# Splitting the first MLP weights by blocks of columns over more slots, with the row sums' addition on VectorE

**Profile.** One profiled execution on the slowest core, in us unless ns is written; L12 is line 12 of the kernel. 1 busy time (PEld: TensorE's weight loads), 2 busy tenths in 40 slices (PEclk: granted clock), 3 DMA queues, 4 the chain that ended last, 5 costly groups with the idle time before them and its releaser, 6 DMA issues.

```text
span 1186.0 us, 24913 instructions
## 1 busy us (share of the span) xinstructions
PE 1109.4 (94%) x7703; PEld 873.5 (74%) x7703; DVE 902.7 (76%) x3309; ACT 733.7 (62%) x1833; POOL 634.6 (54%) x864
## 2 busy tenths in 40 slices
PE   4666799999999999999999999999999999999997
PEld 2344587787678778768877876888977888888886
DVE  5999999879998988998987999893168655536341
ACT  5666686677678668767856876874453444535331
POOL 4999877657776666777766677673000111111211
PEclk9876899999999999999999999999999999999999
DMA  8310011110001111000112000000071365326301
GB/s 268 79 44 10 7 26 26 26 46 10 7 16 39 26 41 34 7 8 22 38 28 52 17 7 7 29 2 2 18 280 36 119 233 201 125 92 227 138 29 42
DMA packets 80362, 73.07 MB, mean 62 GB/s; under 512 B 60454, under 2 KB 60454, under 8 KB 79728
## 3 DMA queue, kind: packets, MB, share of 16 engines
q1 hardware_dynamic: 74064, 56.11, 15.2%
q0 software_dynamic: 3520, 10.75, 2.7%
q10 hardware_dynamic: 2656, 4.74, 1.1%
HBM read 62.14 MB, written 10.22 MB: 61 GB/s over the span
## 4 chain that ended last, share of the span: by engine, by line
PE 81%; POOL 6%; DVE 4%; ACT 4%; issue 4%; DMA 0%; SPq 0%; ACTq 0%; DVEq 0%; POOLq 0%
PE mlp L698 22%; PE mlp L689 16%; PE pv_ps L667 6%; PE sc L638 5%; PE tp L647 4%; PE tp L834 4%; PE tp L835 3%; PE tp L838 3%; PE sc L807 3%; PE sc L816 3%; PE sc L808 3%; DVE top L1203 2%; POOL win_l L493 2%; PE prep_ps L611 2%; PE mlp L791 2%
## 5 line engine op out<-in xcount | busy, mean ns | idle before, releaser
L698 PE MATMUL mlp<-g,wout 128*128 128x320 f32 (+1 forms) x1024 | 277.1, 412 | 1.5 <-issue 1.2
L1203 DVE MAX8 top<-larger_of 128x8 f32<-128x288 f32 x576 | 246.6, 449 | 2.3
L522 POOL TENSOR_TENSOR probs<-scores,probs 128x576 f32<-128x576 f32 x144 | 204.2, 1418 | 67.6 <-ACT probs L944 62.7
L698 PEld LDWEIGHTS mlp<-g,wout 128*128 128x128 f32 x1024 | 185.1, 190 | 64.0 <-issue 22.4
L1212 DVE MATCH_REPLACE8 larger_of<-top,larger_of 128x288 f32<-128x288 f32 x432 | 189.1, 443 | 0.0
L937 ACT COPY scores<-sc 128x288 f32<-128x288 f32 x288 | 103.4, 405 | 113.0 <-PE sc L638 98.0
L689 PE MATMUL mlp<-x_h,win_h 128*128 128x256 f32 (+1 forms) x512 | 163.3, 319 | 6.4 <-ACT mlp L1011 5.0
L689 PE MATMUL mlp<-x_h,win_l 128*128 128x256 f32 (+1 forms) x512 | 151.6, 296 | 0.0
L689 PE MATMUL mlp<-x_l,win_h 128*128 128x256 f32 (+1 forms) x512 | 151.5, 296 | 0.0
L1203 DVE MAX8 top<-smaller_of 128x8 f32<-128x288 f32 x288 | 128.9, 448 | 0.0
L480 POOL TENSOR_TENSOR smaller_of<-scores 128x288 int32<-128x288 int32 x144 | 115.4, 802 | 13.7 <-ACT scores L937 12.5
(11 more groups left out here) (226 smaller groups left out, 2142.6 us busy)
## 6 DMA issues: line engine op xcount, KB each, us to landing
w_exp<-in_moe_w SPq DMA_DIRECT2D x16, 2048.0 KB, 13.1
raw_q<-in_q SPq DMA_DIRECT2D x64, 64.0 KB, 2.1
raw_k<-in_k SPq DMA_DIRECT2D x32, 128.0 KB, 2.3
vals<-in_v SPq DMA_DIRECT2D x32, 128.0 KB, 2.4
g<-in_moe_w_in SPq DMA_DIRECT2D x4, 1024.0 KB, 5.2
wout<-in_moe_w_out SPq DMA_DIRECT2D x1, 4096.0 KB, 14.1
x_rows<-g ACTq DMA_DIRECT2D x12, 256.0 KB, 2.0
x_rows<-g ACTq DMA_DIRECT2D x8, 192.0 KB, 2.1
```

Of the source, the lines that this page charges most:

```text
L522: pool.tensor_tensor(pr, scores[:, T % NSC, :], pr, ALU.subtract).then_inc(mask_done, 1)
L698: mm = pe.matmul(mlp_ps[bank_][:, 0:NB[blk]], wout[:, c, i * P:(i + 1) * P], g[:, c * NB[blk]:(c + 1) * NB[blk]], start=(c == 0), stop=(c ...
L1203: ins = dve.max(ranks(T, half, 8 * r, 8 * r + 8), folds(T, half))
```

**Starting point.**

- median of 3 runs: 1189.33 us (1187.14 to 1189.51)
- profiled execution, its own time: 1187.78 us
- span in the profile: 1186.0 us
- TensorE matmul busy: 1109.4 us (94%)
- VectorE busy: 902.7 us (76%)
- ScalarE busy: 733.7 us (62%)
- GpSimd busy: 634.6 us (54%)
- chain that ended last: PE 81%, POOL 6%, DVE 4%, ACT 4%, issue 4%
- of it, POOL win_l L493: 2%

**Reference program.**

```python
scores = q @ k.T / sqrt(64)                 # q, k, v: (4, 8, 576, 64)
kth = 32nd largest of each row
attn = softmax(where(scores >= kth, scores, -1e9));  x = attn @ v      # x: (2304, 512)
h = x @ moe_w_in                            # (512, 2048)
g = where(h > 0, h, exp(min(h, 0)) - 1)
x2 = g @ moe_w_out                          # (2048, 512)
# then: expert = argmax(norm(x2) @ norm(emb).T / tau), out = gate * relu(x2 @ w1[e]) @ w2[e]
```

**Modification.** Instead of 32 pieces (row block c, 256 columns) the split takes 8 blocks p of 256 columns with all four row blocks, each in two halves of 128 x 512. One half is split in each odd slot from 1 to 31. The load is 8 transfers of 512 KB into five places in `g` (`HOME`); blocks 5, 6 and 7 wait for the place to be free. In the first batch TensorE waits for block i // 2 before hidden chunk i, and ScalarE, before it writes hidden values into a place of `g`, for the split of the last block staged there. The addition of 1e-9 moves from GpSimd to VectorE.

```diff
-        def pieces_in(s):
-            return [divmod(n, 8) for n in range(8 * KD) if 1 + n * 2 // 3 == s]
+        HOME = (0, 1, 2, 3, 4, 3, 2, 4)
+
+        def halves_in(s):
+            return [divmod(n, 2) for n in range(2 * 8) if 1 + n * 2 == s]
+
+        def staged(p, half):
+            raw = g[:, HOME[p] * KD * PIECE:(HOME[p] + 1) * KD * PIECE].rearrange("p (c n) -> p c n", c=KD)
+            return raw[:, half * KD // 2:(half + 1) * KD // 2, :]
...
# SyncE
-            def load_w_in(c):
-
-                if c >= 2:
-                    sp.wait_ge(win_ls, 8 * (c - 1))
-                sp.dma_start(g[:, (c % 2) * DF:(c % 2 + 1) * DF],
-                             w_in[c * P:(c + 1) * P, :]).then_inc(wraw_in[c % 2], 16)
+            def load_w_in(p):
+
+                earlier = [at for at in range(p) if HOME[at] == HOME[p]]
+                if earlier:
+                    sp.wait_ge(win_ls, 2 * earlier[-1] + 2)
+                sp.dma_start(g[:, HOME[p] * KD * PIECE:(HOME[p] + 1) * KD * PIECE].rearrange("p (c n) -> p c n", c=KD),
+                             w_in[:, p * PIECE:(p + 1) * PIECE].rearrange("(c p) n -> p c n", p=P)).then_inc(wraw_in[HOME[p]], 16)
...
             load_raw(1)
             load_vals(0, 1)
+            for p in range(2, 5):
+                load_w_in(p)
             sp.dma_start(wout[:, :, :], w_out.rearrange("(c p) n -> p c n", p=P)).then_inc(wout_in, 16)
...
-                if u in (3, 4):
-                    load_w_in(u - 1)
+                if u == 5:
+                    load_w_in(6)
+                    load_w_in(5)
+                if u == 6:
+                    load_w_in(7)
# GpSimd
-            def total(T):
-
-                sum_ = rowsum[:, T % 4:T % 4 + 1]
-                wait(pool, exp_done, T + 1)
-                pool.tensor_scalar(sum_, sum_, 1e-9, 1.0, ALU.add, ALU.mult).then_inc(sum_done, 1)
...
-            def split_w_in(c, i):
-                at = slice(i * PIECE, (i + 1) * PIECE)
-                raw = g[:, (c % 2) * DF + i * PIECE:(c % 2) * DF + (i + 1) * PIECE]
-                pool.wait_ge(win_hs, 8 * c + i + 1)
-                pool.tensor_tensor(win_l[:, c, at], raw, win_h[:, c, at].bitcast(F32),
+            def split_w_in(p, half):
+                pool.wait_ge(win_hs, 2 * p + half + 1)
+                pool.tensor_tensor(split_to(win_l, p, half), staged(p, half), split_to(win_h, p, half).bitcast(F32),
                                    ALU.subtract).then_inc(win_ls, 1)
...
-                if 0 <= s - 3 < NT:
-                    total(s - 3)
                 if 0 <= s - 2 < NT:
                     mask(s - 2)
# TensorE
                     if kind == "hidden":
+                        if (mb, blk) == (0, 0) and i % 2 == 0:
+                            wait(pe, win_ls, 2 * (i // 2) + 2)
                         if i == 0:
 
-                            wait(pe, win_ls, 8 * KD)
# ScalarE
+                        if (mb, blk) == (0, 0) and i % 4 == 0:
+
+                            last = max(p for p in range(8) if HOME[p] == i * NB[0] // (KD * PIECE))
+                            wait(act, win_ls, 2 * last + 2)
...
# VectorE
+            def total(T):
+                sum_ = rowsum[:, T % 4:T % 4 + 1]
+                wait(dve, exp_done, T + 1)
+                chain.mark(dve.tensor_scalar(sum_, sum_, 1e-9, None, ALU.add), ("total", T))
+
             def reciprocal(T):
-                wait(dve, sum_done, T + 1)
+                chain.until(("total", T))
...
                 if new is not None:
                     without(new, 1, 0)
+                if summed is not None:
+                    total(summed)
                 if old is not None:
                     threshold(old)
```

More of the change, by code:

```diff
@@ L170, in attention_moe_program @@
         raw_in, wout_in, emb_in = sem("raw_in"), sem("wout_in"), sem("emb_in")
-        wraw_in = [sem("wraw_in0"), sem("wraw_in1")]
+        wraw_in = [sem(f"wraw_in{home}") for home in range(5)]
         v_in = [sem(f"v_in{j}") for j in range(NPAIR)]
@@ L186, in attention_moe_program @@
         logits_done, logits_out = sem("logits_done"), sem("logits_out")
-        g_done, sum_done = sem("g_done"), sem("sum_done")
+        g_done = sem("g_done")
         row_ready, x2_out = sem("row_ready"), sem("x2_out")
@@ L363, in attention_moe_program, with split_to @@
         PIECE = DF // 8
-        def pieces_in(s):
-            return [divmod(n, 8) for n in range(8 * KD) if 1 + n * 2 // 3 == s]
+        HOME = (0, 1, 2, 3, 4, 3, 2, 4)
[4 more added lines that the diff above has]
+            return raw[:, half * KD // 2:(half + 1) * KD // 2, :]
+        def split_to(w, p, half):
+            return w[:, half * KD // 2:(half + 1) * KD // 2, p * PIECE:(p + 1) * PIECE]
         LEFT = END - START - TB * (B - 1)
@@ L535, in _ @@
                     divide(s - 3)
-                for c, i in pieces_in(s):
-                    split_w_in(c, i)
+                for p, half in halves_in(s):
+                    split_w_in(p, half)
             pool.wait_ge(r_logit, 1)
@@ L1016, in mlp, with w_in_high @@
                         act.dma_start(x2_dram[tok:tok + rows_, :], row(i, rows_)).then_inc(x2_out, 16)
[L1019 to L1023, removed]
+            def w_in_high(p, half):
+                if half == 0:
+                    act.wait_ge(wraw_in[HOME[p]], 16 * HOME[:p + 1].count(HOME[p]))
+                act.copy(split_to(win_h, p, half), staged(p, half)).then_inc(win_hs, 1)
             act.dma_start(raw_emb, emb).then_inc(emb_in, 16)
@@ L1066, in _ @@
                     prep(u + 1, 2)
-                for c, i in pieces_in(s):
-                    w_in_high(c, i)
+                for p, half in halves_in(s):
+                    w_in_high(p, half)
             def norms(k):
```

**Predicted.** GpSimd was taken to bound the slots until about 128 us, then VectorE, with TensorE full from the first MLP matmul. 6 to 8 us won early, 1 to 2 taken off: "1189.3 - 6 = 1183.5 us", range 1178 to 1190.

**Effect.** About level: a run takes 0.25% more time than it did.

The changed kernel is slower by 0.25%: 1192.22 us (median of 14 runs, 1188.06 to 1196.41) against 1188.57 us before (14 runs, 1186.95 to 1190.61), ratio 1.0025, 95% interval 1.0014 to 1.0036. In 12 more runs beside the kernel before it took 1192.32 us, ratio 1.0023 (1.0008 to 1.0039). Its own runs lie over 8 to 11 us, those of the kernel before over 3.4 to 5.5 in each group of runs.

What follows compares the result with a forecast made beforehand.

Steps and rivals of the forecast that it cites:

- GpSimd paced the slots: Until about 128 us GpSimd sets the pace: 5.0 us of a 5.27 us slot, falling to about 4.4 us after the change.
- VectorE is the next limit: In the split's slots, after the change, VectorE becomes the limit at 4.85 to 4.95 us a slot.
- its terms, 4.7 and 0.1 us: VectorE's need per slot before the change, 4.7 us, and the tiny operation it gains, about 0.1 us.
- the earlier start comes through to the end: First MLP matmul, at 142 us, comes 6 to 8 us earlier; TensorE is full from there, so the end should gain too.
- Ready only a slot before their matmuls: Late blocks of the split are ready only a slot before their matmuls; one of three reasons to take off 1 to 2 us.
- The feared loss by VectorE's added operation: Added operation in all 144 slots delays thresholds and TensorE by 0.07 us a slot, 10 us in all; slower had chance 0.10.
- this rival's 1193 us: Strongest way to a slower end: 10 us lost by VectorE's added operation, less the 6 won; slower had chance 0.10.

**Why the prediction was wrong.**

The forecast was 1183.5 us, 6 us faster; the kernel became 3.7 us slower by the medians (1192.2 against 1188.6 us).

**Main cause: the order of the loads.** It costs 5 us, more than the split wins. The change puts five blocks of w_in (2.5 MB) and then w_out (4 MB) ahead of the q and k of the third pair of heads; before, 2 MB and w_out stood there. Three of the five blocks are issued only at 15.0 us, right ahead of w_out, whose packets then moved from 20.8 to 33.9 us instead of 17.2 to 29.4. TensorE waited 6.3 us for the third pair instead of 0.8, and the reciprocal of tile 4 came 4.0 us later relative to that of tile 0. With w_out issued behind those loads and nothing else changed, the kernel took 1187.2 us instead of 1192.2, and 0.9973 (0.9960 to 0.9986) of the kernel before instead of 1.0025 (1.0014 to 1.0036). In the kernel before, the same edit gave nothing (1.0002). The prediction read only the splits out of the diff and never asked which loads the w_in blocks and w_out delay; its sum has no term for them. This step failed. The traces hold about half of the 5 us: tile 20 came at 129.3 to 130.9 us in four profiles of kernels with w_out late, and at 130.9 to 134.1 us in six of the changed kernel. Where the other half arises is open. The mean clock does not explain it, as runs at the same mean granted clock differ by as much (at 0.966 to 0.969: 1187.2 to 1190.1 against 1192.0 to 1196.4 us).

**Right in kind, too large in size: GpSimd paced the slots, and VectorE is the next limit.** It forecast 0.32 to 0.42 us less per slot with VectorE as the limit at 4.85 to 4.95 us (its terms, 4.7 and 0.1 us, add up to 4.8). Moving the addition off GpSimd alone took the 16 slots from tile 4 to 20 from 83.1 to 81.1 us, so GpSimd did pace them. The changed kernel took 78.3 us for them, 0.30 us less each, with VectorE busy 24.90 of 25 us; further profiles gave 78.3 to 80.7. But those are slots behind a stall. Four profiles of kernels with w_out late, without the stall, gave 79.8 to 81.2 us, 0.12 to 0.21 us less each, about half of the forecast, with VectorE at 22.3 to 24.0 of 25 us, near its limit but not full. With w_out late and nothing else changed tile 20 came 3.9 us earlier than before, where 6 to 8 were forecast.

**Wrong: that the earlier start comes through to the end.** The start of the MLP was forecast 6 to 8 us earlier; in the profiled pair it was 0.6 us (141.5 instead of 142.1 us), in five further profiles 0.9 to 4.0. Even where it was earlier, a part was lost behind it. With the addition alone moved in the kernel before, it came 2.4 us early and the time stayed (1.0003). With w_out moved and the addition on GpSimd TensorE began at 138.6 us, 3.5 us early, and at tile 32 was 1.0 us ahead (197.2 against 198.2). Two things took it in that trace. First, a first hidden chunk of 3.1 us at 1.2 GHz, where the kernel before took 2.0 at 2.4 GHz. This differs from one execution to the next: of six profiles of the changed kernel two have 3 us and four 2.0. TensorE was idle for about 2 us shortly ahead of it in the kernel before (2.14 us, full clock behind it), in the changed one (2.03 us, half clock) and in another profile of the changed one (2.15 us, full clock), so that gap alone doesn't decide. Four spare transposes in each of the slots 14 to 24, beside those two edits, went with a chunk of 2.0 us and the lowest median, 1184.5 us, but its ratio of 0.9967 (0.9956 to 0.9978) overlaps that without them, 0.9984 (0.9968 to 0.9999): their worth is not shown. Second, a wait of 1.0 us for the last block of the split ahead of chunk 14. "Ready only a slot before their matmuls" was named in the forecast, within 1 to 2 us. Splitting the last block two slots earlier removed this wait and gave no time that can be shown (1.0014 against 1.0025, overlapping), so its net price is open.

**Unforeseen: the clock behind the MLP's start.** In the profiled pair the changed kernel has stretches at half clock at 646 and 929 us, worth about 1.6 and 1.0 us, and the kernel before has one at 239 us, 1.2 us, that the changed one lacks. The one at 646 us follows a 1.02 us gap of TensorE that another profile of the very same kernel has too, at full clock, in a run of 1185.6 us. Such stretches differ from one execution to the next, so they bear on how far one kernel's runs lie apart more than on the median. In 12 runs on one chip those of 1192.8 us or more had a mean granted clock of 0.966 to 0.968, those of 1190.4 or less 0.973 to 0.980. That goes with the clock as the difference between runs, but no profile caught a run over 1192 us, so what makes the slower half of the runs stays open.

**The feared loss by VectorE's added operation** was put at 0.07 us a slot for 144 slots, 10 us. It did not come: from tile 40 to 106, where TensorE is full, the kernels with it on VectorE took 368.3 us and those with it on GpSimd 367.7 to 368.1, under 0.01 us a slot, and alone in the kernel before the addition gave 1.0003 (0.9993 to 1.0013). That this rival's 1193 us lies near the measured 1192.2 is chance: the kernel ended on the wrong side by a way that the forecast had not named.

**What to carry to other kernels.**

A diff that moves weight loads moves every load behind them in the same queue: list what is issued next, when it is needed, and by how much it comes later, before pricing the compute. A gain ahead of a stage where TensorE is full is not yet a gain at the end: here 3.5 us at the start had become 1.0 us a few slots on, and a first chunk at half clock and a late block were part of it. Look at the granted clock where the stage starts, in more than one profile. When one kernel's own runs lie 10 us apart, no single profile pair explains a median that is 4 us off: take several profiles of the same kernel first, and compare runs at the same mean granted clock.

**What the runs showed of the hardware.**

- The issue of one 64 KB load on SyncE's queue took 0.37 us behind 1.5 MB of w_in in rows of 1 KB, and 5.49 us with the 4 MB of w_out issued between them. In the kernel before, where w_out came without those 1.5 MB, the first two small loads behind it took 0.37 and 0.49 us and the third 3.44. What stands behind in the queue waits for that too.
- w_in in rows of 1 KB moved more slowly than in rows of 8 KB. A packet of 1 KB took 46 ns (median, 2560 packets), one of 8 KB 309 ns (259 packets): 22 against 27 GB/s on each of the 16 DMA engines. Both lines below are the rate of all in slices of 1.75 us from the start, the first of the changed kernel, the second of the kernel before. In the sixth slice (8.75 to 10.5 us) nearly all of it is w_in; from the seventh on the changed kernel's 1 MB runs out and small packets mix in:

```profile
GB/s 0 126 126 125 132 322 298 144 147 177 348 294 313 377 401 389 380 389 339 207 111 15 0 0 5 112 120 109 72 0 0 5 0 0 0 0 2 89 12 0
```

```profile
GB/s 0 127 124 130 135 421 398 349 240 120 242 393 367 404 392 386 327 204 91 0 0 0 5 77 54 120 122 128 393 126 0 5 0 0 0 60 43 0 0 0
```

  322 against 421 GB/s. The Trainium skill, "DMA: Bandwidth & Descriptors", section "Specifications", gives 512 B as the least transfer for line rate; by that both would be alike. The measurement decides.
- A gap of 1.02 us in TensorE's work was followed by 3.4 us at 1.2 GHz in one execution and by none in another of the same kernel; one such stretch cost 1.0 to 1.4 us where TensorE is full.
- GpSimd's subtraction took 734 ns on 128 x 256 and 1272 ns on 128 x 512, so the wider half block saves 13% of the split's time.
